# Query and key rounds mixed in the attention, and the first four FFN steps among the last pair's work

### What is the reference?

```python
# attention: q, k, v are (4, 8, 576, 64); factor = 4, scale = 1 / sqrt(64)
out_d = softmax(scale * mean4(q) @ mean4(k).T) @ mean4(v)       # means over 4 rows
mask = np.abs(pos[:, None] - pos[None, :]) < factor
out_local = softmax(np.where(mask, scale * q @ k.T, -1e9)) @ v
x = (np.repeat(out_d, factor, axis=2) + out_local)              # -> (2304, 512)
# FFN: w_in (512, 2048), w_out (2048, 512)
h = x @ w_in
x = (h * np.tanh(log1p(exp(h)))) @ w_out
# experts: e = argmax(x @ w_gate + modality_bias[modality_id]), w1 (8, 512, 1024), w2 (8, 1024, 512)
out[mask_e] = gate_w * (np.maximum(x[mask_e] @ w1[e], 0) @ w2[e])
```

### What does the change do?

- The six rounds of a quad come in the order q0, q1, k0 in the even period and q2, k1, k2 in the odd one; the first of them stands ahead of the turns of the pooled probabilities, and the third behind both local turns. The loads' waits follow.
- ScalarE makes the copies 2 and 3 of the probabilities one behind the other, behind the pooled exponential.
- The local scores of pair 1 are made in period 0, and ScalarE makes the first quad's key copies, which were VectorE's.
- FFN steps 0 to 3 stand on TensorE among the last pair's work, with the gate work of steps 0 and 1 on ScalarE and VectorE there too. From step 4 on an output product stands four steps behind its input product in the first block, where it stood two.

The diff, cut to its core:

```diff
@@ -252,10 +252,16 @@
 
         SPLIT_X = 14
 
+        ROUNDS = ((0, 0), (0, 1), (1, 0), (0, 2), (1, 1), (1, 2))
+
         def turning(p):
 
             g = p // 2 + 1
-            return (g, p % 2) if g < NQUAD else None
+            return [(g, *rnd) for rnd in ROUNDS[p % 2 * NCH:(p % 2 + 1) * NCH]] if p < NPAIR and g < NQUAD else []
+
+        def turned_no(g, is_k, c):
+
+            return 6 * g + (ROUNDS.index((is_k, c)) if g else NCH * is_k + c) + 1
 
         const_done = sem("const_done")
         cleared = sem("cleared")
@@ -399,7 +405,7 @@
             def load_raw(g, is_k):
 
                 raw, src = (kraw, k) if is_k else (qraw, q)
-                wait(sp, turned, 6 * (g - 2) + 3 * is_k + 3 if g >= 2 else 0)
+                wait(sp, turned, turned_no(g - 2, is_k, NCH - 1) if g >= 2 else 0)
                 for s in range(2):
                     for h in range(2):
                         sp.dma_start(raw[s * D:(s + 1) * D, g % 2, :, :, h, :].rearrange("p c r d -> p (c r) d"),
@@ -652,7 +658,7 @@
 
             def turned_copy(g, is_k, c, b):
 
-                act.wait_ge(turned, 6 * g + 3 * is_k + c + 1)
+                act.wait_ge(turned, turned_no(g, is_k, c))
                 wait(act, pool_scored, 2 * g - 2)
                 src = bank(b, 2 * CH).rearrange("p (s n) -> p s n", s=2)
                 if is_k:
@@ -691,36 +697,36 @@
                 last.then_inc(w_hi, 1)
 
             def period(p):
-                t = turning(p) if p < NPAIR else None
+                t = turning(p)
+                if t:
+                    turned_copy(*t[0], TURN_BANK)
                 if p:
                     copy_probT(p - 1, 0, KD, NY0)
                     copy_probT(p - 1, 1, KD, NY1)
+                exp_local(p)
                 if t:
-                    turned_copy(*t, 0, TURN_BANK)
-                if p < NPAIR:
-                    exp_local(p)
-                if t:
-                    turned_copy(*t, 1, TURN_BANK)
+                    turned_copy(*t[1], TURN_BANK)
                 if p:
                     copy_od(p - 1)
+                exp_pooled(p)
+                if p:
                     copy_probT(p - 1, 2, KWIN, GRP * P)
+                    copy_probT(p - 1, 3, KWIN, GRP * P)
                 if t:
-                    turned_copy(*t, 2, TURN_BANK)
-                if p:
-                    copy_probT(p - 1, 3, KWIN, GRP * P)
-                if p < NPAIR:
-                    exp_pooled(p)
+                    turned_copy(*t[2], TURN_BANK)
                 for j in slabs_hi(p):
                     split_hi(j)
 
-            for c in range(NCH):
-                turned_copy(0, 0, c, FIRST_TURN[0][c])
+            for is_k in range(2):
+                for c in range(NCH):
+                    turned_copy(0, is_k, c, FIRST_TURN[is_k][c])
+
             def x_part_hi(i):
                 wait(act, mm1, i * NF)
                 for kk in range(NK):
                     act.copy(xh[:, kk, :], xT[:, ds(i * TB + kk * N, TB)]).then_inc(x_hi, 1)
 
-            for p in range(NPAIR + 1):
+            for p in range(NPAIR):
                 if p == SPLIT_X:
                     act.wait_ge(x_out, 3 * (H // 2))
                     act.wait_ge(turned, 6 * NQUAD)
@@ -736,30 +742,50 @@
                     last = act.copy(e_part(buf + c, which, 0), wsraw[:, c % NRAW, which * DM:(which + 1) * DM])
                 last.then_inc(ws_hi, 1)
 
+            def gate_exp(c, j):
+                act.wait_ge(mm1, c + 1)
+                wait(act, g_lo, c - 1)
+                act.activation(Eb[:, j % 2, :], bank(j % 4, TB), ACT.Exp).then_inc(e_done, 1)
+
+            def gate_inverse(c, j):
+                act.wait_ge(t_done, c + 1)
+                wait(act, g_done, c - 1)
+                act.activation(Rb[:, j % 2, :], Tb[:, j % 2, :], ACT.Ln, bias=2.0).then_inc(ln_done, 1)
+                act.wait_ge(ln_done, c + 1)
+                act.activation(Rb[:, j % 2, :], Rb[:, j % 2, :], ACT.Exp, scale=-1.0).then_inc(r_done, 1)
+
+            def last_period():
+                p = NPAIR - 1
+                split_hi(IN_ATT)
+                gate_exp(0, 0)
+                copy_probT(p, 0, KD, NY0)
+                copy_probT(p, 1, KD, NY1)
+                gate_inverse(0, 0)
+                gate_exp(1, 1)
+                copy_od(p)
+                g_part_hi(0, 0)
+                copy_probT(p, 2, KWIN, GRP * P)
+                copy_probT(p, 3, KWIN, GRP * P)
+                split_hi(IN_ATT + 1)
+                gate_inverse(1, 1)
+
             def ffn_block(i):
                 first_block, last_block = isinstance(i, int) and i == 0, isinstance(i, int) and i == NTB - 1
-                for j in range(NF):
+                for j in range(2 if first_block else 0, NF):
                     c = i * NF + j
                     par = j % 2
                     if last_block and j >= LATE:
                         act.wait_ge(mm2, i * NF + j - LATE + 1)
                         expert_hi(0, 0, j - LATE)
-                    act.wait_ge(mm1, c + 1)
-                    wait(act, g_lo, c - 1)
-                    act.activation(Eb[:, par, :], bank(j % 4, TB), ACT.Exp).then_inc(e_done, 1)
-                    if j >= 1 or not first_block:
-                        g_part_hi(c - 1, 1 - par)
+                    gate_exp(c, j)
+                    g_part_hi(c - 1, 1 - par)
                     if first_block and j == NF - 1:
                         act.wait_ge(x_out, 3 * NPAIR)
                     if j == NF - 1 and not last_block:
                         x_part_hi(i + 1)
                     if first_block and IN_ATT + j < NF:
                         split_hi(IN_ATT + j)
-                    act.wait_ge(t_done, c + 1)
-                    wait(act, g_done, c - 1)
-                    act.activation(Rb[:, par, :], Tb[:, par, :], ACT.Ln, bias=2.0).then_inc(ln_done, 1)
-                    act.wait_ge(ln_done, c + 1)
-                    act.activation(Rb[:, par, :], Rb[:, par, :], ACT.Exp, scale=-1.0).then_inc(r_done, 1)
+                    gate_inverse(c, j)
                     if j == 1 and not first_block:
                         y_evac(i - 1)
 
@@ -778,6 +804,7 @@
                         act.wait_ge(mm2, i * NF + NF)
                     act.copy(yrow[:, s, :], bank(4 + s)).then_inc(y_out, 1)
 
+            last_period()
             ffn_block(0)
             ffn_block(1)
             with act.Fori(2, NTB - 1) as i:
@@ -863,12 +890,6 @@
             dve.wait_ge(masked, 3)
             dve.memset(ploc[:, :, LW:LW + 1], 1e-9)
 
-            def turned_copy_first(c):
-                dve.wait_ge(turned, 3 + c + 1)
-                dve.tensor_copy(kT[:, 0, :, c * CH:(c + 1) * CH],
-                                bank(FIRST_TURN[1][c], 2 * CH).rearrange("p (s n) -> p s n", s=2)
-                                ).then_inc(turned_out[1], 1)
-
             def pool_turned(g, is_k, c):
 
                 dve.wait_ge(turned_out[is_k], 3 * g + c + 1)
@@ -963,38 +984,33 @@
                 ).then_inc(x_out, 1)
 
             def period(p):
-                t = turning(p) if p < NPAIR else None
-                if p < NPAIR:
-                    max_local(p)
-                    shift_local(p)
+                t = turning(p)
+                max_local(p)
+                shift_local(p)
                 if t:
-                    pool_turned(*t, 0)
-                if p < NPAIR:
-                    max_pooled(p)
-                    shift_pooled(p)
-                    sum_local(p)
-                    invert_local(p)
-                if t:
-                    pool_turned(*t, 1)
+                    pool_turned(*t[0])
+                max_pooled(p)
+                shift_pooled(p)
+                sum_local(p)
+                invert_local(p)
                 if p:
                     add_up(p - 1, 0, POOL_BANK, SD, LT - 1, 1)
-                if p < NPAIR:
-                    sum_pooled(p)
-                    invert_pooled(p)
+                sum_pooled(p)
+                invert_pooled(p)
+                if t:
+                    pool_turned(*t[1])
                 if p:
                     add_up(p - 1, 1, LOC_BANK, 0, 0, GRP)
                 if t:
-                    pool_turned(*t, 2)
+                    pool_turned(*t[2])
                 if p:
                     add_up(p - 1, 2, LOC_BANK + 1, 0, GRP, GRP)
 
-            for c in range(NCH):
-                turned_copy_first(c)
             for is_k in range(2):
                 for c in range(NCH):
                     pool_turned(0, is_k, c)
             dve.wait_ge(later_clear, 2)
-            for p in range(NPAIR + 1):
+            for p in range(NPAIR):
                 period(p)
                 if p == 2:
                     bias_tables()
@@ -1046,34 +1062,43 @@
...
+                    ffn_step(i, j, before)
+
+            def ffn_step(i, j, before):
+                c = i * NF + j
+                par = j % 2
```

(94 more changed lines are left out.)

### What did one profiled run look like?

One profiled execution on the slowest core, in us unless ns is written; L12 is line 12 of the kernel. 1 busy time (PEld: TensorE's weight loads), 2 busy tenths in 40 slices (PEclk: granted clock), 3 DMA queues, 4 the chain that ended last, 5 costly groups with the idle time before them and its releaser, 6 DMA issues.

```text
span 866.6 us, 15749 instructions
## 1 busy us (share of the span) xinstructions
PE 810.7 (94%) x5245; PEld 702.1 (81%) x5246; DVE 446.2 (51%) x898; ACT 382.8 (44%) x751; POOL 195.2 (23%) x208
## 2 busy tenths in 40 slices
PE   4889989799999999999999999996999999999994
PEld 3777777688899899889989989985778888888883
DVE  6687786688555565555555555687631111111110
ACT  2566665576544544543454454660432222222221
POOL 2456666574200200010020020003111111111110
PEclk9999999999999999999999999998999999999997
DMA  9999996300000000000000003120521111111110
GB/s 144 153 176 160 170 182 164 123 25 1 37 1 1 1 36 0 0 36 0 0 36 0 0 0 101 59 74 37 186 81 49 36 48 36 47 36 48 36 36 15
DMA packets 87663, 51.43 MB, mean 59 GB/s; under 512 B 63936, under 2 KB 76736, under 8 KB 87616
## 3 DMA queue, kind: packets, MB, share of 16 engines
q1 hardware_dynamic: 84496, 40.87, 23.5%
q0 software_dynamic: 3120, 9.96, 3.5%
HBM read 41.38 MB, written 9.70 MB: 59 GB/s over the span
## 4 chain that ended last, share of the span: by engine, by line
PE 77%; POOL 8%; issue 5%; DVE 4%; ACT 3%; DMA 1%; SPq 1%; POOLq 0%; DVEq 0%; ACTq 0%
PE ps L1434 8%; PE ps L1544 8%; PE ps L1546 8%; PE ps L1545 8%; PE ps L1435 7%; PE ps L1436 7%; PE ps L1397 7%; PE ps L1402 7%; PE ps L1396 7%; POOL pwin L534 2%; PE ps L1567 2%; POOL ppool L542 2%; POOL vdraw L517 1%; PE ps L1451 1%; POOL WA L549 1%
## 5 line engine op out<-in xcount | busy, mean ns | idle before, releaser
L749 ACT ACTIVATE Eb<-ps 128x384 f32<-128x384 f32 x96 | 47.2, 492 | 139.2 <-PE ps L1402 138.7
L1055 DVE TENSOR_SCALAR Tb<-Eb 128x384 f32<-128x384 f32 x96 | 40.0, 417 | 121.8 <-ACT Eb L749 121.3
L562 POOL TENSOR_TENSOR xl<-xT,xh 128x384 fp32r<-128x384 f32 x24 | 26.7, 1141 | 281.0 <-ACT xh L721 281.0
L1396 PE MATMUL ps<-xh,WA 128*128 128x384 f32 x240 | 80.8, 337 | 0.8 <-DVE xT L959 0.8
L1397 PE MATMUL ps<-xh,WA 128*128 128x384 f32 x240 | 81.5, 339 | 0.0
L1434 PE MATMUL ps<-WA,gh 128*128 128x512 f32 x180 | 73.4, 408 | 3.6 <-DVE gl L1006 3.6
L1065 DVE TENSOR_TENSOR Eb<-Eb,Rb 128x384 f32<-128x384 f32 x96 | 57.1, 595 | 34.8 <-ACT Rb L762 34.6
L760 ACT ACTIVATE Rb<-Tb 128x384 f32<-128x384 f32 x96 | 50.5, 526 | 53.0 <-DVE Tb L1057 53.0
L1237 DVE TENSOR_TENSOR hTl<-ps,hTh 128x1024 fp32r<-128x1024 f32 x19 | 23.3, 1224 | 96.4 <-ACT hTh L807 96.4
L1436 PE MATMUL ps<-WA,gl 128*128 128x512 f32 x180 | 71.1, 395 | 0.0
L1435 PE MATMUL ps<-WA,gh 128*128 128x512 f32 x180 | 70.9, 394 | 0.0
(11 more groups left out here) (229 smaller groups left out, 1891.9 us busy)
## 6 DMA issues: line engine op xcount, KB each, us to landing
wsraw<-in_moe_w_dram SPq DMA_DIRECT2D x32, 256.0 KB, 3.5
qraw<-in_q_dram SPq DMA_DIRECT2D x32, 144.0 KB, 4.8
kraw<-in_k_dram SPq DMA_DIRECT2D x32, 144.0 KB, 5.2
vdraw<-in_v_dram SPq DMA_DIRECT2D x16, 288.0 KB
y_rows<-yrow SPq DMA_DIRECT2D x6, 768.0 KB, 3.6
vwin<-in_v_dram SPq DMA_DIRECT2D x32, 122.5 KB
Wraw<-in_moe_w_in_dram SPq DMA_DIRECT2D x10, 256.0 KB, 4.6
Wraw<-in_moe_w_out_dram SPq DMA_DIRECT2D x10, 256.0 KB, 6.6
```

Of the source, the lines that this page charges most:

```text
L1396: pe.matmul(dst, hi, xh[:, kk, :], start=(kk == 0), stop=False)
```

### What were the times without the change?

| | us |
|---|---|
| median of 3 runs | 870.26 (867.83 to 872.88) |
| the profiled execution | 868.39 |
| its span | 866.6 |
| TensorE busy in the span | 810.7 (94%) |
| VectorE busy | 446.2 (51%) |
| ScalarE busy | 382.8 (44%) |
| GpSimd busy | 195.2 (23%) |

### Faster or slower?

Change in run time: -0.68%.

The changed kernel takes 862.60 us, the median of 7 runs (858.15 to 863.69), beside 867.83 us for the kernel before (7 runs, 865.61 to 872.88). The ratio is 0.9932, with a 95% interval of 0.9903 to 0.9960: 5.2 us off, where 10.8 were forecast. The profiled execution took 862.66 us, its span is 860.9 us, TensorE is busy 811.1 us of it (94%), as before.

The account below looks back on a forecast made before the run. TensorE was taken as nearest to a limit, though not full in the attention. Terms of 6 + 1.8 + 4 = 11.8 us off 870.3, less about 1 for ScalarE's longer queue, gave 859.5 us, range 853.5 to 866.5.

Parts of the forecast that it names:

- the junction's: Last pair into first FFN block: waits before first output products go, 5.2 us, less 1.2 us for ppool; net 4 us.
- the full periods': Attention: of 14 us of waits for pT, qz and ppool, half a microsecond back in each of twelve periods, 6 us.
- The forecast's term for the start: Start of the attention: three key copies leave VectorE, on which pooled scores and the first pooled maximum waited; gain 1.8 us.
- The reason given for the periods: Attention: mixing query rounds (0.96 us ScalarE, 0.95 VectorE) with key rounds (0.48, about 0.54) evens out both engines.
- The named way to a slower kernel: Attention: TensorE waits 2 us for keys in seven quads, early exp_pooled eats the reordering's saving: about 875 us; slower, chance 0.04.

### Why the time fell by half of what was forecast

**The time, 862.60 us, lies in the forecast's range (859.5 us, 853.5 to 866.5), and a part of that is luck.** The forecast took 10.8 us off 870.3 us, and 5.2 us came. The kernel before measured 867.83 us beside the changed one; from there the same sum gives 857.0 us, 5.6 us too low. Of its terms the junction's held, and the largest, the full periods', did not.

**The cause of the measured gain** is the last pair's junction with the FFN. With FFN steps 0 to 3 among the last pair's work and nothing else changed, the kernel took 862.94 us against 867.24 (ratio 0.9932 to 0.9972); with only the attention reordered it took 868.76 (0.9986 to 1.0035). The forecast had argued that the first output product's wait of 2.44 us and four smaller ones would go, less 1.2 us of waiting for ppool at the earlier turn: 4 us. That step was right in the main. The wait is 0.52 us, and the stretch from the last pair to FFN block 1 shrank from 83.52 to 80.18 us, with 5.6 us of it at half clock; with fewer loads and the clock up it is 77.88 us. The wait for ppool did not come in the changed kernel; with fewer loads it was 0.88 us.

**The step that failed** is the 6 us for the full periods, half a microsecond in each of twelve. Most of the waits that it named did shrink: 3.4 us for ppool are gone, those for qz fell from 4.4 to 2.6 us, and those for pT, in front of local and pooled products together, from 6.8 to 5.9. The forecast's term for the start, 1.8 us, came true in these profiles: 2.3 us were won by the third period (31.96 against 34.28). But the last pair's local scores started at 142.91 us where they had started at 143.36, so the periods from the third on, 8.53 us on average, were even longer than the 8.39 before. What took the gain is the loads. Their packets filled 105.7% of 16 engines' time from 15 to 143 us before and 108.1% after, at 168 and 164 GB/s. The old order just kept behind them: its issuing queue stood 13.9 us for buffers that TensorE had yet to free. In the new order that wait is 0.3 us, and TensorE waits for keys, windows and, through ScalarE, weight slabs.

With v's window loads left out from the third pair on, the periods fall to 7.33 to 7.45 us and the last pair starts at 134.02 us; with the same loads left out, the old order starts it at 140.94. So the reordering is worth 6.9 us when loads keep up, close to the 7.8 us that were forecast for periods and start together. With all loads it is worth nothing that stands clear of the spread of single profiles: the old order started the last pair at 143.36 us and, with only the junction changed, at 141.12; the new one at 142.91, with only the attention changed at 142.53, and with its rounds unmixed at 141.93. How little room the loads left can be estimated from the windows of the second last pair: with only the junction changed, with only the attention changed, and with the rounds unmixed, TensorE waited for them until 145.67 to 146.30 us. The kernel before came to them at 147.11, some 1 us later. The forecast had the reason in hand: it read that the queue issues almost without a gap from 86.12 to 102.44, and the page's DMA row stood at 9 in six of the attention's seven whole slices. It still took off 6 us, as if that left room for half a microsecond a period.

Whether the DMA engines or the queue that issues to them sets the rate is not separated: the run with fewer loads relieves both. For the engines speaks that the four issues for q or k took 2.91 us on average from 30 us on in the old order with few loads, and 3.6 us in the same order with all.

**A part of the loss is the clock's.** In the first 170 us the changed kernel's TensorE stood at its 1.2 GHz level for 30.7 us, against 10.2 before. The mean clock of whole executions points the same way: 0.964 to 0.976 in the 27 executions with the reordered attention and all loads, 0.975 to 0.987 in the 33 with the old one for which it is on record. Windows and two lines of local scores of the changed kernel:

```profile
76.00:81.00 5.00, 4.58 (x67) 3.98 (x65) 4.38 (x11) 4.40 (x11) 4.62 (x6) 1.00 1.01 196
...
91.00:96.00 5.00, 5.00 (x73) 4.41 (x73) 1.70 (x5) 0.49 (x2) 4.38 (x5) 0.50 1.22 143
...
143.00:148.00 5.00, 5.00 (x50) 4.43 (x50) 1.51 (x3) 1.31 (x3) 4.59 (x6) 0.50 1.02 264
```

```profile
81.27 1.25 PE L1321 MATMUL ps<-kT,qz 128*64 128x41 f32 x36
...
93.41 2.15 PE L1321 MATMUL ps<-kT,qz 128*64 128x41 f32 x36
```

Each of the four low stretches begins within 2 us of the end of a wait of 1.5 to 2.6 us, one of them still during it; this one, at 87, follows the 1.50 us at 85.84. There the clock is 0.50, and the same 36 matmuls take 2.15 us in place of 1.25. The period that began at 81.01 lasted 11.98 us, though its waits of 1.50 and 0.71 us make only 2.2 of the 4.5 us above the 7.45 that it lasted with fewer loads. Where the loads were fewer, the clock was low for 6.8 us in all.

From the third period's start to the last pair's, 1,438 matmuls in both, the changed kernel took 110.95 us, of which TensorE was busy 97.81; with fewer loads it was 100.08, of which 92.08 were busy. So an estimate is that of the 10.9 us that the loads cost there 5.1 are more waiting and 5.7 the same matmuls taking longer, at a granted clock of 0.92 against 0.97.

The Trainium skill, page "TensorE: Matmul & The Clock Gate", Part 1 (The HAM clock gate), has the array at half clock by default and released by activity. The falls behind the changed kernel's waits go with that. But a wait does not always bring one: with the rounds unmixed none followed a wait of 1.65 us that ended at 76.70, nor in the kernel before one of 2.44 us that ended at 164.79. And the three low stretches of the kernel before follow no wait above 0.76 us. What else brings them stays open, and no run held the clock up with the stalls in place.

**The reason given for the periods was wrong in one part.** The forecast held that mixing query and key rounds evens out ScalarE and VectorE and so shortens the periods. With the rounds unmixed and all else as changed, the kernel took 861.90 us, no longer than the 862.60 of the mixed one. Where loads did not hold it, its periods were 7.45 and 6.83 us long in turn, the mixed kernel's 7.44 and 7.33. What shortens a period is the rest of the reordering; which of the first round ahead of the pooled turns, the earlier pooled exponential and the joined copies does it was not taken apart.

**The named way to a slower kernel came true in part.** A quad's keys are wanted a period earlier, and the forecast had named as its danger waits of 2 us for them in each of seven quads. TensorE waited 6.3 us for keys in five places, 1.3 of it at the start as before. But with the rounds unmixed, so that keys are wanted as late as before and all else is as changed, the waits only moved to weight slabs, for which ScalarE stood 4.01 us ahead of a copy of q, and to v's windows, and the time stayed at 861.90 us. The early date was not the cause; that the loads came no faster was.

**Why the loads run at 164 to 168 GB/s** is not shown, since no run varied the size of a packet. Of the 62,354 packets of that stretch 53,168 are under 512 bytes. The Trainium skill, page "DMA: Bandwidth & Descriptors", section "Why small descriptors are slow (HBM only)", gives a 256-byte descriptor a fixed overhead of its own; no run here shows that price.

### What carries over to other kernels?

Before a gain on a compute engine is counted, read whether the DMA engines are already full under it: if the rate of a stretch cannot rise, its bytes over that rate bound it from below, even if no engine waits for a load yet. The issuing queue's waits for buffers are no such reserve: 13.9 us of them vanished here and the attention grew no shorter; the four issues for q or k took 4.3 us on average from 30 us on, where they had taken 3.6. A wait booked on an engine may be a load one step back, when a slow load stands ahead of an urgent copy in the same engine's order. And a change made of two parts is best timed in two parts: here one gave all of it, and single profiles, in which the same order's last pair starts at 141.12 or 143.36 us, could not have shown which.

### What did the runs show of the hardware?

- A stall of TensorE can cost more than its length: behind or during four waits of 1.5 to 2.6 us of the changed kernel the granted clock was at 0.5 for 3 to 10 us, and the same 36 matmuls took 2.15 us against 1.25. It does not always: none followed waits of 1.65 and 2.44 us in two other profiles. A fuller TensorE (18.86 us of 20) kept its full clock.
- The issues of a load were longer where there were more loads: the four for q or k took 2.65 to 3.86 us from 30 us on with v's window loads left out, and up to 4.44 us in the kernel before and 5.03 us in the changed one with them.
- Packets' time above 100% of 16 engines' span (105.7% to 108.7%) went with a mean of 164 to 168 GB/s in five kernels; at 68.4% and 71.3% TensorE waited for no load from 30 us to the end of the attention.
